# Two pairs of score banks, and the scan constants moved from PSUM to SBUF, in a gated linear attention loop ahead of two expert layers

**Trace summary.** The page is one execution under the profiler, slowest core; times in us unless marked ns, Lnnn a source line. Parts: engine busy times, 40 slices in busy tenths (PEclk is TensorE's granted clock), DMA queues, the critical chain, the costliest instruction groups (busy, mean ns, idle before and its releaser), DMA issues.

```text
span 1277.2 us, 20420 instructions
## 1 busy us (share of the span) xinstructions
PE 1210.4 (95%) x7357; PEld 1089.5 (85%) x7358; DVE 504.4 (39%) x833; ACT 397.4 (31%) x765; POOL 153.2 (12%) x184
## 2 busy tenths in 40 slices
PE   4999559999999879999999999999999999999998
PEld 4898439989989859999999999988888899999997
DVE  5999763443444242232233233234334224223321
ACT  5667414554544331121122122123222112112111
POOL 3455522232232100000000000000000000000000
PEclk9999769999999879999999999999999999999999
DMA  8777222344244233011011011011001101300000
GB/s 302 258 249 256 74 78 87 135 142 142 86 164 169 75 130 99 26 50 50 1 50 49 0 49 49 0 50 51 1 1 50 50 1 50 123 0 0 25 25 25
DMA packets 50964, 102.86 MB, mean 81 GB/s; under 512 B 7184, under 2 KB 32784, under 8 KB 50784
## 3 DMA queue, kind: packets, MB, share of 16 engines
q1 hardware_dynamic: 42304, 84.28, 19.2%
q0 software_dynamic: 3520, 10.82, 2.7%
q10 hardware_dynamic: 5088, 7.08, 1.6%
HBM read 87.42 MB, written 14.75 MB: 80 GB/s over the span
## 4 chain that ended last, share of the span: by engine, by line
PE 91%; DVE 3%; DMA 2%; issue 1%; ACT 1%; SPq 1%; POOL 0%; ACTq 0%; DVEq 0%; POOLq 0%
PE bank L763 11%; PE bank L765 11%; PE bank L764 11%; PE bank L778 10%; PE bank L780 10%; PE bank L779 10%; PE bank L672 3%; PE bank L684 3%; PE bank L686 3%; PE bank L685 3%; PE bank L674 3%; PE bank L673 3%; PE bank L695 2%; PE bank L580 1%; PE bank L563 1%; PE bank L589 1%
## 5 line engine op out<-in xcount | busy, mean ns | idle before, releaser
L997 ACT ACTIVATE act_hi<-bank 128x512 fp32r<-128x512 f32 x192 | 114.9, 598 | 583.6 <-PE bank L765 583.6
L778 PE MATMUL bank<-w_hi,act_hi 128*128 128x384 f32 x768 | 258.5, 337 | 0.0
L780 PE MATMUL bank<-w_hi,act_lo 128*128 128x384 f32 x768 | 258.1, 336 | 0.0
L779 PE MATMUL bank<-w_lo,act_hi 128*128 128x384 f32 x768 | 258.1, 336 | 0.0
L763 PE MATMUL bank<-xt_hi,w_hi 128*128 128x512 f32 x576 | 228.2, 396 | 2.9 <-DVE xt_lo L1419 2.9
L764 PE MATMUL bank<-xt_lo,w_hi 128*128 128x512 f32 x576 | 227.8, 396 | 0.0
L765 PE MATMUL bank<-xt_hi,w_lo 128*128 128x512 f32 x576 | 227.8, 395 | 0.0
L1446 DVE SCALAR_TENSOR_TENSOR act_lo<-bank,act_hi 128x512 fp32r<-128x512 f32 x192 | 132.2, 689 | 163.8 <-ACT act_hi L997 163.8
L778 PEld LDWEIGHTS bank<-w_hi,act_hi 128*128 128x128 f32 x768 | 144.4, 188 | 1.1
L779 PEld LDWEIGHTS bank<-w_lo,act_hi 128*128 128x128 f32 x768 | 144.4, 188 | 0.9
L780 PEld LDWEIGHTS bank<-w_hi,act_lo 128*128 128x128 f32 x768 | 144.4, 188 | 0.0
(11 more groups left out here) (188 smaller groups left out, 1359.6 us busy)
## 6 DMA issues: line engine op xcount, KB each, us to landing
inputs<-qka SPq DMA_DIRECT2D x24, 512.0 KB, 4.0
w_raw<-w1a SPq DMA_DIRECT2D x8, 1536.0 KB, 6.9
w_raw<-w2a SPq DMA_DIRECT2D x8, 1536.0 KB, 6.5
w_raw<-w1b SPq DMA_DIRECT2D x8, 1536.0 KB, 6.4
w_raw<-w2b SPq DMA_DIRECT2D x8, 1536.0 KB, 6.6
inputs<-gated SPq DMA_DIRECT2D x24, 256.5 KB, 2.7
vin<-v SPq DMA_DIRECT2D x24, 256.0 KB, 4.2
x_rows<-x_sb ACTq DMA_DIRECT2D x24, 192.0 KB, 2.3
```

The costliest lines, as they stand in the source:

```text
L778: pe.matmul(o, act_hi[:, f, r], w2_hi[:, f, :], start=(f == 0), stop=False)
L779: pe.matmul(o, act_hi[:, f, r], w2_lo[:, f, :], start=False, stop=False)
L780: last = pe.matmul(o, act_lo[:, f, r], w2_hi[:, f, :], start=False, stop=(f == FT - 1))
L997: act.activation(act_hi[:, f, :], d_h[f % BANKS][:, :], ACT.Relu).then_inc(dh_hi, 1)
```

**Old kernel.**

| what | us |
|---|---|
| time, median of 3 runs (lowest to highest) | 1277.83 (1274.33 to 1278.89) |
| the profiled execution's own time | 1278.89 |
| its span | 1277.2 |
| busy in the span: PE, PEld, DVE, ACT, POOL | 1210.4, 1089.5, 504.4, 397.4, 153.2 |
| busy from 60 to 100 us: PE, DVE, ACT, POOL | 40.00, 37.49, 28.11, 19.73 |
| busy from 20 to 60 us: PE, DVE, ACT, POOL | 39.35, 33.32, 29.38, 16.50 |
| two score groups of the steady loop (L563) start at | 77.70 and 82.76 |

**Computes.**

```python
def _attn_ref(q, k, v, alpha):              # 4 batches, 8 heads, 768 steps, head size 48, f32
    state = np.zeros((B, H, D, D)); y = np.zeros_like(q)
    for t in range(S):
        state = alpha[:, :, t, :, None] * state + np.einsum('bhd,bhe->bhde', k[:, :, t], v[:, :, t])
        y[:, :, t] = np.einsum('bhd,bhde->bhe', q[:, :, t], state)
    return y
...
def reference(...):
    x = attention output as 3072 rows of 384
    x = _moe_ref(x, ...)       # 8 experts 384 -> 1024 -> 384, each row goes to its top expert, relu
    return _moe2_ref(x, ...)   # 4 experts, every row through all of them, weighted by probabilities
```

**Patch.** The scores get four PSUM banks instead of two, used in turns by even and odd steps, and the score matmuls wait for the masking two steps back instead of one. The two banks come from `ends` and `starts`, which become SBUF tensors of the same size. The instructions are otherwise the same, in the same order.

```diff
+        starts = sb(early, "starts", [P, W])
+        ends = sb(early, "ends", [P, W])
...
-        p_score = [bank[0], bank[1]]
-        ends, starts = bank[2], bank[3]
+        p_score = [[bank[0], bank[1]], [bank[2], bank[3]]]
...
             def front(m, b, least):
+                j = least % 2
                 pe.wait_ge(oper_ready, m + 1)
-                if least >= 1:
-                    pe.wait_ge(probs_ready, m)
+                if least >= 2:
+                    pe.wait_ge(probs_ready, m - 1)
...
-                        last = pe.matmul(p_score[g][:, a * P:(a + 1) * P], inp[b][r, W + a * P:W + (a + 1) * P],
+                        last = pe.matmul(p_score[j][g][:, a * P:(a + 1) * P], inp[b][r, W + a * P:W + (a + 1) * P],
                                          inp[b][r, a * P:(a + 1) * P], start=True, stop=True)
...
-                    last = dve.tensor_tensor(pairs(scores[j][:, u, :]), pairs(p_score[u][:, :]),
+                    last = dve.tensor_tensor(pairs(scores[j][:, u, :]), pairs(p_score[j][u][:, :]),
                                              causal[:, :, :].to_broadcast([P, PAIRS, P]), ALU.mult)
```

**Forecast.** The prediction took TensorE to bound the loop before, at 5.06 us a step, and a ring of VectorE and GpSimd work after. Terms +11 +1 -2 = +10 us gave 1288 us, range 1282 to 1293.

**Outcome.** Run time went up by 0.92%.

| | before | after |
|---|---|---|
| median, us (lowest to highest, 6 runs each) | 1277.81 (1273.94 to 1278.89) | 1286.61 (1284.17 to 1291.22) |
| the profiled execution's span | 1277.2 | 1286.3 |
| VectorE busy in the span | 504.4 | 521.8 |
| TensorE busy from 60 to 100 us | 40.00 | 36.93 |

The ratio of after to before is 1.0092, 95% interval 1.0075 to 1.0109: on 1277.8 us that is 9.6 to 13.9 us. It rests on more executions than the table: 23 are on record after the change, with a median of 1288.87 us. The forecast was 1288, with a range of 1282 to 1293.

A forecast was written before the change was run, and what follows sets the result against it.

The forecast's parts named there:

- The delay is not absorbed: Steady recurrence loop: the suffix scan's later start lengthens every step, from 5.06 to about 5.7 us, above what TensorE needs.
- ring: Recurrence loop: GpSimd starts only after the state decay, and the next suffix scan only after GpSimd; period about 5.7 us.
- about 5.7: Predicted period of one recurrence-loop step in us after the change, against 5.06 before.
- the whole hold of 0.65 us: Suffix scan waiting for GpSimd's second operation would start 0.83 and 0.48 us later, on average 0.65 us.
- 17 steps at 0.65 us, 11 us together: Recurrence loop: about 17 steps each lose 0.65 us to the held suffix scan, +11 us.
- 1 us lost and 2 us gained at the head: Start: scan overlaps with GpSimd add about 1 us; the second score group's 3.72 us mask wait goes, 2 us credited.
- The expert phases behind do not change: Expert phases after the attention loop: predicted unchanged, with no term in the sum.
- The rival: Loop: scan not held, TensorE keeps 5.06 us, 2 to 4 us off the head, about 1275 us; faster given 0.04.

**Why the prediction was right.**

**The main cause.** Moving the suffix scan's constant from PSUM to SBUF gave that scan two SBUF inputs, while GpSimd runs a product that reads SBUF at the same time. The scan was then held until the product ended: 2.13 us instead of 1.22. The forecast had inferred this from two different VectorE operations of the routing stage (1.58 and 0.36 us); these runs show it on the scan itself. With only that constant moved, the kernel took 1289.35 us (ratio 1.0094, 1.0072 to 1.0116), as much as with the whole change (1.0092); with only the other constant moved it took 1278.55 (1.0005, 0.9989 to 1.0021). With the whole change but GpSimd's products left out, the scan was back at 1.22 us and the loop at 5.06 us a step. The Trainium skill (SBUF — State Buffer, section Who interferes with whom) says that a VectorE instruction with two SBUF inputs contends with a GpSimd instruction that reads SBUF. These runs agree, with 2.13 against 1.22 us.

**The delay is not absorbed: right.** The prediction saw a ring: decay of the state, both products, suffix scan, `cum` scan, decay. After the change the period of the steady loop was 5.59 us, against 5.06 us when TensorE set it; TensorE's busy time from 60 to 100 us fell from 40.00 to 36.93 us. The forecast "about 5.7" was 5.06 plus the whole hold of 0.65 us, and 0.1 too long. Both parts of it were off: the scan lasted 0.91 us longer, not 0.65, as it now started at the same point of every product, about 0.2 us behind its start. The period grew by only 0.53 us, as VectorE had had idle time before: it was busy for 37.49 of the 40 us from 60 to 100 us, and for 39.49 after.

**17 steps at 0.65 us, 11 us together: right in sum, partly by luck.** From the fifth step to the last, 19 periods, the average went from (129.11 - 34.34) / 19 = 4.99 to (141.13 - 34.10) / 19 = 5.63 us, 0.64 us a step and 12.3 us together. That evenness hides two parts: against the steady 5.06 us the step grew by only about 0.53 us, but the last steps of before ran at 4.66 us (products at 124.45 and 129.11), faster than TensorE's steady pace, and the ring took those to about 5.6 as well. Some 0.8 us of the 12.3 came only with the second pair of banks (the next part): in the trace with both constants in SBUF and one pair, the same 19 periods averaged 5.59 us, 106.2 us in all against 94.8 before.

**1 us lost and 2 us gained at the head: the gain was mis-sized.** Together the two terms came to -0.2 us instead of -1: GpSimd's first product of the fifth step began at 34.10 instead of 34.34 us. The second score group no longer waits for the first mask, but it does not start 3.7 us earlier: the head's own collisions hold the products back, and it starts at 17.92 instead of 19.23.

```profile
14.52 2.29 DVE L1060 TENSOR_TENSOR_SCAN suf<-inputs,ends 128x512 f32<-128x512 f32 x1
...
15.68 2.18 POOL L471 TENSOR_TENSOR inputs<-inputs,suf 128x512 f32<-128x512 f32 x1
...
17.92 2.08 PE L565 MATMUL bank<-inputs 64*128 64x128 f32 x16 [1.74 <-POOL inputs L471]
```

Here GpSimd is the one held: its product, normally 1.27 us, takes 2.18. The third score group began at 23.90 instead of 26.15 us, and from there the gain was lost in two places at once. One is the queue of loads. The first reload was issued at 24.01 instead of 26.26 us, but this instruction then took 3.56 us instead of 1.59, so it was through at 27.57 and 27.85, and the load landed at about 30.4 and 30.8. Before and after, the two rows of that reload:

```profile
26.26 1.59 SPq L349 DMA_DIRECT2D inputs<-gated  x1
```
```profile
24.01 3.56 SPq L350 DMA_DIRECT2D inputs<-gated  x1
```

The other is ScalarE, which was no earlier than before. TensorE now stood idle twice for its copies (1.46 and 1.31 us) and was busy for only 1.72 of the 4 us from 24 to 28 us. From 28 to 32 us its granted clock was then 0.59 of 2.4 GHz, near the lower level of 1.2 GHz, where before it was 1.00. In this trace the wait for ScalarE ended last: the suffix scan that needs the reloaded gates began at 30.97 us, directly behind a sum of logits that had waited 4.30 us for ScalarE, and not behind the load. Before the change it began at 30.79 us, and there it waited for the load.

```profile
28.50 1.82 PE L582 MATMUL bank<-turn,yt_sb 128*128 128x104 f32 x8 [1.31 <-ACT yt_sb L813]
...
30.86 0.19 DVE L1087 TENSOR_REDUCE logit<-bank 128x8 f32<-128x32 f32 x1 [4.30 <-ACT x_sb L822]
30.97 1.22 DVE L1060 TENSOR_TENSOR_SCAN suf<-inputs,ends 128x512 f32<-128x512 f32 x1
```
```profile
30.79 1.22 DVE L1058 TENSOR_TENSOR_SCAN suf<-inputs,bank 128x512 f32<-128x512 f32 x1 [1.12 <-DMA inputs<-gated]
```

With both constants in SBUF but a single pair of banks, TensorE was busy without a break from 24 to 32 us, and the loop's last mask began at 152.06 us instead of 153.25 (one trace of each). That kernel took 1289.19 us (1.0090, 1.0067 to 1.0113): in the time, the second pair has no value or cost here that can be measured.

**"The expert phases behind do not change": nearly.** Of the 12.0 us at the end of the loop, 11.1 arrived at the routed experts and 9.1 at the end of the span. From the last first-layer matmul group of the routed experts to the first of the dense ones the traces show 29.2 us before and 26.4 after, but 27.4 also in the kernel with `starts` alone moved, whose loop and time are those of before. So at least 1.8 of these 2.8 us come and go between executions without the change. The dense experts then took 818.0 us before and 819.2 after, but 819.4 with `starts` alone moved, so this 1.2 us cannot be put down to the change either. What sets that gap was not tried and stays open; the timed ratio, 9.6 to 13.9 us, covers the loop's 12.

**The rival fell.** It said that the scan is not held, that TensorE keeps the loop at 5.06 us, and that 2 to 4 us come off the head, for 1275 us. This would have needed the scan at 1.22 us with GpSimd busy; over 60 to 120 us its mean was 2.13 to 2.14 us in each traced kernel that had `ends` in SBUF and the products in place.

**What to carry to other kernels.**

Before a constant operand moves between PSUM and SBUF, count the SBUF inputs of the VectorE instruction that reads it, and look in the timeline whether a GpSimd operation overlaps that instruction. An operand in PSUM can be what lets the two run side by side; of two like operands only the one whose reader overlaps matters (0 against 11 us here). And a wait that ends early in the head is worth little when the next link is a transfer behind a busy queue or an engine with work of its own ahead (2.25 us at the third score group became 0.2 here): follow it to the next instruction that waits for data before crediting it.

**What the runs showed of the hardware.**

- Either engine can be the one held, the one that came second: VectorE's scan for up to about 1.07 us (2.29 against 1.22), GpSimd's product for about 0.9 us (2.18 against 1.27; it had started 1.16 us behind the scan). In both the wait is part of the duration, with no idle time shown before it, so a mean of 2.1 us beside 1.2 us at the same shape is the sign to look for.
- A load issued earlier into the busy queue took longer to issue and landed at much the same time. The first reload was issued at 20.56, 24.01, 26.26 and 27.41 us in four of the kernels (products left out; whole change; before; one pair of banks with both constants in SBUF), and the issue took 8.02, 3.56, 1.59 and 0.34 us; the load landed 10.5, 6.4, 4.5 and 3.4 us after its issue began, at 31.1, 30.4, 30.8 and 30.8 us.
